# Shorter start of a fused attention and two-expert-layer kernel: low parts moved to GpSimd, warm-up transposes dropped, gate and mask steps reordered

**Profile.** One profiled execution on the slowest core, in us unless ns is written; L12 is line 12 of the kernel. 1 busy time (PEld: TensorE's weight loads), 2 busy tenths in 40 slices (PEclk: granted clock), 3 DMA queues, 4 the chain that ended last, 5 costly groups with the idle time before them and its releaser, 6 DMA issues.

```text
span 961.0 us, 19742 instructions
## 1 busy us (share of the span) xinstructions
PE 935.0 (97%) x6570; PEld 840.0 (87%) x6571; DVE 446.9 (47%) x1233; ACT 313.5 (33%) x850; POOL 259.4 (27%) x336
## 2 busy tenths in 40 slices
PE   7998999999999999999999999999999999999996
PEld 6777999989999899999899999988888888888884
DVE  6876564564565564565555553354222222222221
ACT  4545342343343333333333432222112222222221
POOL 2441111231231231221222224454810006610000
PEclk9999999999999999999999999999999999999998
DMA  8644123222222222222222213237111116111110
GB/s 233 199 120 130 35 60 81 67 67 66 67 67 75 67 79 56 67 78 75 67 69 64 67 45 133 95 124 266 40 44 39 44 44 218 44 44 44 44 44 24
DMA packets 106894, 78.99 MB, mean 82 GB/s; under 512 B 85312, under 2 KB 85312, under 8 KB 106817
## 3 DMA queue, kind: packets, MB, share of 16 engines
q1 hardware_dynamic: 102288, 64.32, 23.5%
q0 software_dynamic: 4240, 13.66, 3.7%
q10 hardware_dynamic: 288, 0.00, 0.0%
HBM read 56.44 MB, written 21.79 MB: 81 GB/s over the span
## 4 chain that ended last, share of the span: by engine, by line
PE 83%; DVE 6%; issue 5%; POOL 2%; ACT 2%; DMA 1%; ACTq 0%; POOLq 0%; DVEq 0%; SPq 0%
PE attn L306 5%; PE attn L308 5%; PE attn L307 5%; PE acc_a L306 5%; PE acc_b L306 5%; PE acc_a L308 4%; PE acc_b L308 4%; PE acc_a L307 4%; PE acc_b L307 4%; PE attn L923 4%; PE acc_a L312 4%; PE acc_b L312 4%; PE acc_b L314 3%; PE acc_b L313 3%; PE acc_a L314 3%
## 5 line engine op out<-in xcount | busy, mean ns | idle before, releaser
L742 POOL TENSOR_TENSOR probs<-scores,row_inv 128x256 f32<-128x256 f32 x96 | 67.3, 723 | 255.6 <-DVE row_inv L1755 255.6
L312 PE MATMUL acc_b<-xT_w,w 128*128 128x384 f32 x256 | 89.5, 350 | 3.2 <-DVE ab L1799 3.2
L312 PE MATMUL acc_a<-xT_w,w 128*128 128x384 f32 x256 | 90.3, 353 | 1.3 <-DVE xT_w L1792 0.7
L313 PE MATMUL acc_b<-xT_w,w 128*128 128x384 f32 x256 | 86.5, 338 | 0.0
L314 PE MATMUL acc_b<-xT_w,w 128*128 128x384 f32 x256 | 86.5, 338 | 0.0
L314 PE MATMUL acc_a<-xT_w,w 128*128 128x384 f32 x256 | 86.4, 338 | 0.0
L313 PE MATMUL acc_a<-xT_w,w 128*128 128x384 f32 x256 | 86.4, 338 | 0.0
L306 PE MATMUL attn<-bufs,uT_hi 128*128 (+1 forms) x200 | 80.3, 402 | 0.0
L1327 ACT ACTIVATE scores<-scores,neg_max 128x136 f32<-128x136 f32 x192 | 75.7, 398 | 13.9 <-DVE neg_max L1745 13.9
L308 PE MATMUL attn<-bufs,uT_lo 128*128 (+1 forms) x200 | 78.0, 390 | 0.0
L307 PE MATMUL attn<-bufs,uT_hi 128*128 (+1 forms) x200 | 77.9, 390 | 0.0
(11 more groups left out here) (332 smaller groups left out, 2543.0 us busy)
## 6 DMA issues: line engine op xcount, KB each, us to landing
raw<-in_moe_w SPq DMA_DIRECT2D x40, 512.0 KB, 6.1
x_in<-routed SPq DMA_DIRECT2D x28, 257.0 KB, 3.0
q_nat<-in_q SPq DMA_DIRECT2D x24, 256.0 KB, 3.2
k_nat<-in_k SPq DMA_DIRECT2D x24, 256.0 KB, 4.0
v_nat<-in_v SPq DMA_DIRECT2D x24, 256.0 KB, 4.3
x_mid<-x_out SPq DMA_DIRECT2D x24, 256.0 KB, 2.0
x_in<-x_mid SPq DMA_DIRECT2D x24, 256.0 KB, 2.7
raw<-in_moe_w_out SPq DMA_DIRECT2D x4, 512.0 KB, 9.1
```

The source lines that it names most:

```text
L312: pe.matmul(o, w_hi, x_hi, start=start, stop=False, skip_group_check=True)
L313: pe.matmul(o, w_hi, x_lo, start=False, stop=False, skip_group_check=True)
L742: pool.tensor_tensor(probs[:, at, side * HALF:(side + 1) * HALF], scores[:, at, side, SINKS:], row_inv[:, at].unsqueeze(2).broadcast_to([P ...
```

**Timings so far.**

| | before |
|---|---|
| time, median of 3 runs | 963.57 us |
| the profiled execution: its time, its span | 962.95 us, 961.0 us |
| TensorE matmul busy | 935.0 us (97%) |
| VectorE busy | 446.9 us (47%) |
| ScalarE busy | 313.5 us (33%) |
| GpSimd busy | 259.4 us (27%) |
| share of the chain that ended last on TensorE / VectorE | 83% / 6% |

**Reference program.**

```python
# q, k, v: (4, 8, 768, 64); 4 sink keys and a window of 128 keys
scores = scale * np.matmul(q, k.transpose(0, 1, 3, 2))
keep = is_sink | in_window
scores = np.where(keep, scores, -1000000000.0)
scores = scores - np.max(scores, axis=-1, keepdims=True)
a = np.exp(scores)
a = a / (np.sum(a, axis=-1, keepdims=True) + 1e-09)
attn = np.matmul(a, v)                 # -> x: (3072, 512)
...
h = (x @ w1) * (x @ w2) @ w3           # w1, w2: (512, 1024), w3: (1024, 1024)
x = h @ w_out                          # w_out: (1024, 512)
...
logits = x @ w_gate + modality_bias[modality_id]      # w_gate: (512, 8)
e_idx = np.argmax(logits, axis=1)
out[mask] = gate_w[mask, None] * (np.maximum(x[mask] @ w1[e], 0.0) @ w2[e])   # for each expert e
```

**Modification.** It touches only the first 110 us or so. The eight `WARM` transposes are left out. The low parts of the third and fourth quarter of `w_out` are made by GpSimd, with a semaphore of their own, and no longer by VectorE. VectorE computes the window limits and the flag first, and the masks (their memset too) after its part of `w_out`. `take_v_sinks(0)` moves ahead of the masking of tile 1, where `biases()` was; `biases()` moves behind. Both halves of a tile's masking come ahead of `take_w3T`. ScalarE takes the gate parts between the two halves of the exponentials. TensorE's `gate_T` and `gate_sum` calls move accordingly.

```diff
@@ -51,7 +51,6 @@
     TAB = SLOTS + 3
     CH = 1024
     CHUNKS = 2 * DM * FE // (P * CH)
-    WARM = 8
     SHARES = 4
     NO_SHARE = 128
     RAW = 4
@@ -231,6 +230,7 @@
         x2_full, x2_taken = sem("x2_full"), sem("x2_taken")
         fold_full, fold_hi, fold_lo = map(sem, ("fold_full", "fold_hi", "fold_lo"))
         wide_hi, wide_lo = sem("wide_hi"), sem("wide_lo")
+        w_out_lo = sem("w_out_lo")
         w_out_used = sem("w_out_used")
         wf_whole, wfT_full, wfT_taken = map(sem, ("wf_whole", "wfT_full", "wfT_taken"))
         gparts_full, gparts_taken = map(sem, ("gparts_full", "gparts_taken"))
@@ -760,6 +760,14 @@
                 at = slice(k * CH, (k + 1) * CH)
                 split(w1_home(k), w12[:, 0, at], w12[:, 1, at], k + 1)
 
+            def w_out_low(k):
+
+                pool.wait_ge(wide_hi, k + 1)
+                at = slice(k * CH, (k + 1) * CH)
+                pool.tensor_tensor(w12[:, 3, at], w_out_home(k), w12[:, 2, at].bitcast(F32), ALU.subtract).then_inc(w_out_lo, 1)
+
+            w_out_low(2)
+            w_out_low(3)
             carry_keys(Tile(0, 0))
             normalise(Tile(0, 0), 0)
             normalise(Tile(0, 0), 1)
@@ -941,7 +949,7 @@
                 for quarter in quarters:
                     pe.wait_ge(w3T_lo, 2 * j + 1 + quarter // 2)
                     if j == 0:
-                        pe.wait_ge(wide_lo, quarter + 1)
+                        pe.wait_ge((wide_lo, w_out_lo)[quarter // 2], quarter % 2 + 1)
                     if j >= 2 and quarter == 0:
                         pe.wait_ge(wf_whole, j - 1)
                     for c in range(2 * quarter, 2 * quarter + 2):
@@ -962,7 +970,7 @@
                 if g == 0 and k == 0:
                     pe.wait_ge(wf_whole, FOLD - 1 + which)
                     if which == 1:
-                        pe.wait_ge(wide_lo, NWO + KD)
+                        pe.wait_ge(wide_lo, 2 + KD)
                 if k == 0:
                     pe.wait_ge(xT_lo_done, GT * g + GT)
                     pe.wait_ge(x2_taken, 2 * GT * g)
@@ -1097,9 +1105,6 @@
                 return buf
 
             fold_T(0)
-
-            for _ in range(WARM):
-                pe.transpose(left[:, 0:P], ident[:, :], ident[:, :])
             fold_T(1)
             if_general(pe, general_products)
 
@@ -1137,9 +1142,9 @@
             pe.wait_ge(w3T_lo, 8)
             attn_scores(t[1])
             fold_product(3, 2)
+            gate_T(2)
             pe.wait_ge(scores_read, 3)
             fold_T(4)
-            gate_T(2)
             fold_product(3, 3)
 
             fold_product(4, 0)
@@ -1147,21 +1152,21 @@
             fold_product(4, 1)
             gate_sum(2)
             fold_product(4, 2)
+            gate_T(3)
             fold_T(5)
-            gate_T(3)
             fold_product(4, 3)
 
             fold_product(5, 0)
             gate_parts(3)
             attn_probsT(t[1])
+            fold_product(5, 1)
             gate_sum(3)
-            fold_product(5, 1)
-            gate_T(4)
             attn_transposes(t[2])
             attn_values(t[1])
             pe.wait_ge(w3T_lo, 12)
             attn_scores(t[2])
             fold_product(5, 2)
+            gate_T(4)
             pe.wait_ge(scores_read, 5)
             fold_T(6)
             fold_product(5, 3)
@@ -1172,8 +1177,8 @@
             gate_sum(4)
             attn_probsT(t[2])
             fold_product(6, 2)
+            gate_T(5)
             fold_T(7)
-            gate_T(5)
             fold_product(6, 3)
             attn_transposes(t[3])
             attn_values(t[2])
@@ -1442,8 +1447,8 @@
             gate_parts(0)
             exps(t[0], 1)
             gate_whole(1)
+            take_w3T(3)
             fold_parts(1)
-            take_w3T(3)
 
             gate_T(1)
             gate_whole(2)
@@ -1452,35 +1457,35 @@
             take_q(t[1])
             take_k(t[1])
             take_x(t[0])
+            gate_T(2)
             take_w3T(4)
-            gate_T(2)
 
             exps(t[1], 0)
+            gate_parts(2)
             exps(t[1], 1)
-            gate_parts(2)
             gate_whole(3)
             fold_parts(3)
+            gate_T(3)
             take_w3T(5)
-            gate_T(3)
 
             gate_whole(4)
+            gate_parts(3)
             fold_parts(4)
-            gate_parts(3)
             mlp_x(t[0])
-            gate_T(4)
             take_q(t[2])
             take_k(t[2])
             take_x(t[1])
+            gate_T(4)
             take_w3T(6)
 
             exps(t[2], 0)
+            gate_parts(4)
             exps(t[2], 1)
-            gate_parts(4)
             gate_whole(5)
             fold_parts(5)
             mlp_x(t[1])
+            gate_T(5)
             take_w3T(7)
-            gate_T(5)
 
             gate_whole(6)
             take_q(t[3])
@@ -1605,59 +1610,59 @@
                 at = slice(k * CH, (k + 1) * CH)
                 ve.tensor_tensor(w12[:, 3, at], w_out_home(k), w12[:, 2, at].bitcast(F32), ALU.subtract).then_inc(wide_lo, 1)
 
-            rel, past, near, kept, own, sunk = (scratch[:, j, :] for j in range(6))
-            far = scratch[:, 6, 0:SINKS]
-            key, is_sink, mixed, first = (scratch[:, 8 + j, :] for j in range(4))
-            ve.wait_ge(relation, 3)
-
-            ve.tensor_scalar(past, rel, 0.0, None, ALU.is_ge).then_inc(prep, 1)
-            ve.tensor_scalar(far, rel[:, 0:SINKS], float(P), None, ALU.add).then_inc(prep, 1)
-            ve.memset(mask_add[:, :, :, :], MASKED).then_inc(prep, 1)
-            ve.wait_ge(prep, 3)
-            ve.tensor_scalar(near, past, -float(P), float(P), ALU.mult, ALU.add).then_inc(prep, 1)
-            ve.tensor_tensor(own, past, mixed, ALU.mult).then_inc(prep, 1)
-            ve.wait_ge(prep, 5)
-            ve.tensor_tensor(near, near, rel, ALU.add).then_inc(prep, 1)
-
             ve.wait_ge(limits_in, 16 * 2)
             for j in range(2):
                 ve.scalar_tensor_tensor(out=lim[:, j:j + 1], in0=lim_raw[:, j, 1:2], scalar=float(1 << 32),
                                         in1=lim_raw[:, j, 0:1].bitcast(U32), op0=ALU.mult, op1=ALU.add).then_inc(prep, 1)
-            ve.wait_ge(prep, 8)
+            ve.wait_ge(prep, 2)
             n_lim, w_lim = lim[:, 0:1], lim[:, 1:2]
 
             ve.tensor_scalar(lim[:, 2:3], w_lim, 1.0, None, ALU.is_lt).then_inc(prep, 1)
-            ve.wait_ge(prep, 9)
+            ve.wait_ge(prep, 3)
             ve.scalar_tensor_tensor(out=lim[:, 3:4], in0=w_lim, scalar=float(P), in1=lim[:, 2:3],
                                     op0=ALU.is_gt, op1=ALU.add).then_inc(prep, 1)
-            ve.wait_ge(prep, 10)
+            ve.wait_ge(prep, 4)
             ve.scalar_tensor_tensor(out=lim[:, 4:5], in0=n_lim, scalar=float(SINKS), in1=lim[:, 3:4],
                                     op0=ALU.is_gt, op1=ALU.add).then_inc(prep, 1)
-            ve.wait_ge(prep, 11)
+            ve.wait_ge(prep, 5)
             ve.tensor_scalar(flag_i[0:1, 0:1], lim[0:1, 4:5], 0.0, None, ALU.is_gt).then_inc(flag_known, 1)
 
             take_w3T(0)
             w_out_part(0)
             take_w3T(1)
-            for k in range(1, NWO):
-                w_out_part(k)
+            w_out_part(1)
             if_general(ve, general_vector)
 
+            ve.wait_ge(relation, 3)
+            rel, past, near, kept, own, sunk = (scratch[:, j, :] for j in range(6))
+            far = scratch[:, 6, 0:SINKS]
+            key, is_sink, mixed, first = (scratch[:, 8 + j, :] for j in range(4))
+            ve.tensor_scalar(past, rel, 0.0, None, ALU.is_ge).then_inc(prep, 1)
             ve.tensor_scalar(is_sink, key, n_lim, None, ALU.is_lt).then_inc(prep, 1)
+            ve.tensor_scalar(far, rel[:, 0:SINKS], float(P), None, ALU.add).then_inc(prep, 1)
+            ve.wait_ge(prep, 8)
+
+            ve.tensor_scalar(near, past, -float(P), float(P), ALU.mult, ALU.add).then_inc(prep, 1)
+            ve.tensor_tensor(own, past, mixed, ALU.mult).then_inc(prep, 1)
             ve.tensor_scalar(far, far, w_lim, None, ALU.is_lt).then_inc(prep, 1)
+            ve.wait_ge(prep, 11)
+            ve.tensor_tensor(near, near, rel, ALU.add).then_inc(prep, 1)
+            ve.tensor_scalar(far, far, -1.0, 1.0, ALU.mult, ALU.add).then_inc(prep, 1)
+            ve.wait_ge(prep, 13)
             ve.tensor_scalar(kept, near, w_lim, None, ALU.is_lt).then_inc(prep, 1)
-            ve.wait_ge(prep, 14)
-            ve.tensor_scalar(far, far, -1.0, 1.0, ALU.mult, ALU.add).then_inc(prep, 1)
+            ve.tensor_tensor(sunk[:, 0:SINKS], far, is_sink[:, 0:SINKS], ALU.mult).then_inc(prep, 1)
+            ve.wait_ge(prep, 15)
+
             ve.tensor_tensor(first, kept, past, ALU.mult).then_inc(prep, 1)
             ve.tensor_tensor(own, kept, own, ALU.mult).then_inc(prep, 1)
             ve.wait_ge(prep, 17)
-            ve.tensor_tensor(sunk[:, 0:SINKS], far, is_sink[:, 0:SINKS], ALU.mult).then_inc(prep, 1)
```

(21 more changed lines are left out.)

**Predicted.** TensorE, busy for 97% of the span, was taken to set the end. Gains of 3.0 us against a 1.5 us slower start and 2.2 us of new waits gave +0.7 us, 964.3 us, range 961.3 to 967.0.

**After the run.** Run time went up by 0.79%.

| | before | after |
|---|---|---|
| time, median, measured together | 963.83 us (4 runs, 962.95 to 964.84) | 971.41 us (4 runs, 970.71 to 972.05) |
| the profiled execution's span | 961.0 us | 969.4 us |
| TensorE matmul busy | 935.0 us | 937.3 us |
| GpSimd busy | 259.4 us | 264.6 us |

The ratio is 1.0079, with a 95% interval of 1.0060 to 1.0096. The range of the prediction ended at 967.0 us.

A forecast was written before the change was run, and what follows sets the result against it.

The forecast's parts named there:

- gains of 3.0 us: Gate copies between the halves and masking ahead of w3T's low part save 2.5 us; moving the sinks' values from 55 us, 0.5 us.
- a start 1.5 us slower: Without eight transposes TensorE rests from about 8.1 to 9.7 us; clock rises perhaps at 13 us, first products at half speed: +1.5 us.
- 2.2 us of new waits: TensorE around tile 1's masking: +1.4 us behind the sinks' values, about 0.8 us for the low part of w3T(4).
- 0.8 us behind it for a low part of w3T: The low part of w3T(4), behind the second half of tile 1's masking, adds about 0.8 us.
- 1.2 us together: VectorE's cast and subtraction of the sinks' values, before masking tile 1, take about 1.2 us after GpSimd's delivery.
- GpSimd's delivery: GpSimd delivers the sinks' values, which VectorE takes before masking tile 1, at 43.02 us.
- its 44.5 us: With gate_T(2) ahead, TensorE reaches the transposes that need tile 1's masking at 44.5 us.
- the forecast of 1.4 us: Tile 1's masking, behind the sinks' values, ends its copies at about 45.9 us, so TensorE waits +1.4 us.
- the worry of the prediction about these subtractions: GpSimd's subtractions at 13 to 18 us hold up VectorE's SBUF work; first scores come late, clock rises later: 967 us.

**Why the prediction was wrong.**

The measured ratio is 1.0079 (1.0060 to 1.0096), 971.4 us against 963.8 us. The forecast was 964.3 us, no change that counts, from gains of 3.0 us, a start 1.5 us slower and 2.2 us of new waits.

**The main cause: VectorE takes the sinks' values ahead of the masking of tile 1.** With that call, and the biases that changed places with it, put back, the changed kernel took 965.67 us, 1.0030 of the kernel before; with that exchange alone made in the kernel before, it took 971.36 us, ratio 1.0075 (1.0058 to 1.0093). TensorE waits 3.9 us for the masking at 46 us, and then runs at the 1.2 GHz level (granted clock 0.51 from 50 to 52 us), which adds 1.5 us. The two calls were not moved apart from each other; by the trace the biases' share is a wait of 1.0 us for a low part of w3T behind them, which all four kernels with the biases in the new place have and the others do not.

**The step that failed.** The prediction saw this wait and named its cause, but sized it at 1.4 us, with 0.8 us behind it for a low part of w3T. It took VectorE's cast and subtraction of the sinks' values at 1.2 us together. They took 1.23 and 2.72 us, 2.75 us more, because GpSimd starts its split of w1 as soon as it has delivered the values. With GpSimd quiet there, the same two operations took 0.42 and 0.69 us and the wait fell from 3.9 to 1.0 us. (GpSimd's delivery came 1.4 us later than the forecast had it, and TensorE 1.9 us later than its 44.5 us; these nearly cancel.) The profile of before held the price:

```profile
42.98 1.03 POOL L726 CAST w<-raw 128x1024 fp32r<-128x1024 f32 x1
44.09 2.39 POOL L728 TENSOR_TENSOR w<-raw,w 128x1024 fp32r<-128x1024 f32 x1
...
55.68 2.75 DVE L1721 TENSOR_TENSOR v_sink<-v_sink_raw,v_sink 32x512 fp32r<-32x512 f32 x1
```

The same subtraction took 2.75 us at 55.68 us beside the same kind of work. The prediction quoted that number, but used it only for GpSimd's new subtractions at the start and not for the call that was being moved, although GpSimd's split stood right behind its delivery at 43 us in the timeline of before as well. The page "SBUF — State Buffer" of the Trainium skill, section "Who interferes with whom", says that a VectorE instruction with two SBUF inputs contends with a GpSimd instruction that reads SBUF, calls the ports that they share an exclusive lock, and says that issue order decides who blocks. The traces agree: VectorE's subtraction started 0.23 us after GpSimd's and ended 0.55 us after GpSimd's end at 47.87 us.

**The clock behind a wait was left out.** A wait was priced at its length. In the changed kernel the wait of 3.9 us cost 5.4 us, and where the call was moved alone, one of 4.3 us cost 6.5 us up to the next block. In the changed kernel this is 1.5 of the 4.0 us by which the forecast of 1.4 us fell short; the two operations are most of the rest.

**The gains did not come.** The forecast gave 3.0 us to the new order of gate copies and masking. The gate sums' wait of 1.9 us did go. But ScalarE, with the copy between the halves of the exponentials, now waits 1.8 us for TensorE's gate parts before the second half, so the probabilities came later: TensorE's wait for them rose from 0.6 to 1.5 us. And with both halves of the masking ahead of w3T's low parts, TensorE waited 1.4 us for these once the sinks' values were back in their old place: 0.8 us at tile 1, as forecast, though hidden behind the longer wait in the full change, and 0.6 us at tile 2, which the forecast left out. In that kernel the named waits of TensorE sum to 5.3 us where they were 4.0 us before: a loss of 1.3 us in place of a gain of 3.0 us. With the warm-up transposes back as well, the kernel took 965.39 us, ratio 1.0021 (1.0011 to 1.0032), so what is left of the change costs by itself.

**The start was about right.** The forecast was +1.5 us for leaving out the eight transposes, with the clock up again at perhaps 13 us. Left out alone in the kernel before, they cost 1.65 us (ratio 1.0015, 1.0006 to 1.0025). In the changed kernel the query transposes came 2.2 us late: its products started 0.43 us apart until 15.8 us, and about 0.23 us apart from 16 us on; with the transposes four others already took 0.60 us at 10.4 us, and the products had the fast spacing from their start at 11.5 us. The page "TensorE: Matmul & The Clock Gate" of the Trainium skill, in its Part 1, says that the slow clock is the default and that activity releases it; the trace agrees, with a fast clock that comes some 5 us later when TensorE rests for 1.75 us.

**What does not add up, and why.** Putting the transposes back into the changed kernel gained nothing: 971.34 us. TensorE arrived earlier at the scores of tile 0 and waited 1.24 us for the sink keys, since VectorE's masks took 2.05 and 2.43 us an operation beside GpSimd's subtractions; the last 0.5 us went behind the wait at tile 1, where the low clock then took 2.6 instead of 1.5 us. Here the worry of the prediction about these subtractions was right, but the late start of TensorE hid it. Moving GpSimd's split away gained nothing either (971.76 us): it met VectorE's next subtraction, which then took 2.68 us, and a wait of 1.2 us for a low part of w3T came out from behind the one that had shrunk.

**What stays open.** How much the clock adds behind a given wait differs from run to run, 1.5 to 2.6 us here, and two profiled executions show one more fall of the clock (at 63 and at 83 us), 1.6 us each, that the others do not have. It is not a matter of the change alone: 3 of 27 executions of the kernel before had a mean granted clock of 0.995 too, and took 964.9 to 965.0 us instead of 963. Differences of about 1 us between two of these kernels are therefore not shown by four executions each. Whether GpSimd's subtractions for w_out or the masking order make the larger part of the last 0.2% was not separated by a run; in the trace of the kernel with both put back, the wait for the sink keys adds 1.2 us, the waits of the new order 1.4 us, and the extra fall of the clock 1.6 us, with 0.5 us gained in between.

**What to carry to other kernels.**

Before moving a call on VectorE, look at what GpSimd does right then, and price the call by its duration beside such work, not by its duration alone; an engine that has just delivered an input is often the one that starts its next SBUF work at that moment. On a path where TensorE is hardly ever idle, price a wait of some 4 us with the low clock behind it, about 1.4 to 1.7 times its length here; the wait of 1.0 us at the same place had no low clock behind it. A wait that is taken from one place of a fixed order turns up at the next consumer: add up the waits of the stretch after the edit, not only the one that is gone.

**What the runs showed of the hardware.**

Two VectorE operations that took 0.42 and 0.69 us alone took 1.23 and 2.72 us beside GpSimd's, and nearly the same number came out in three kernels (2.72, 2.72, 2.75 us for the subtraction). In the first microseconds the granted clock in the records reads 1.00 while 512-column matmuls start 0.43 us apart; only their spacing shows the low clock there, by its match with the 0.43 us that stand beside a granted clock of 0.51 and 0.64 at 51.8 to 53.3 us. After waits of 0.9 and 0.5 us with four transposes between them the clock fell to half in one execution, for some 3 us, and cost 1.6 us; after the same two waits it stayed at 1.00 in the profiled execution of the kernel with only the sinks' values and the biases put back.
